# Strassen-like products in every other chunk pair of stage 1, and a reordered head

### What is the reference?

```python
qn = q / (np.linalg.norm(q, axis=1, keepdims=True) + 1e-06)
kn = k / (np.linalg.norm(k, axis=1, keepdims=True) + 1e-06)
s = kn.transpose(0, 2, 1) @ qn / tau          # 256 x 256
a = softmax(s)                                # rows, sum + 1e-9
x = v @ a
h = np.maximum(x @ w_in, 0.0)                 # 256 -> 2048
x = h * h @ w_out                             # 2048 -> 256
xn = x / np.sqrt(np.mean(x * x, axis=-1, keepdims=True) + 1e-06) * rms_g
g, val = xn @ w_gate, xn @ w_val              # 256 -> 1536, twice
out = (g / (1 + np.exp(-g))) * val @ w_out2   # 1536 -> 256
```

### What does the change do?

Stage 1 takes its short tile first. From the second tile on, the even chunk pairs of a tile are 2 x 2 block products with seven products of 256 columns (21 matmuls); the odd pairs stay whole (twelve matmuls of 512 columns) and are added into the banks that hold the sums. The accumulator of a tile is all four banks of `y_psum`, so there is one where there were two; ScalarE copies it out (2048 columns), and GpSimd adds up the four quarters before the norm. The square's sum goes through `bank[0]`, and chunk 12 waits until its root is taken. ScalarE makes the squares of an even pair, VectorE four sums of the quarters; both split three raw quarters and four sums into high and low parts. The seven products of stage 2 take the same form of sums, with single instead of double right operands. `w_out1` comes from the host as quadrants, and its sums are made on GpSimd in the head. The last pieces of `w_out2` are split at the end of stage 1. In the head the squares of q and k are added up in two instructions, four row groups are held back in place of three, and k's norms are rooted and inverted ahead of q's. `v` goes through one raw buffer instead of two.

The diff, cut to its core:

```diff
-HELD = 3
+HELD = 4
 LAG1, LAG2 = 3, 2
+LAG_PAIRS = 2
 BANKS = 4
...
+PAIRS1, PAIRS2 = F1 // 2, F2 // 2
+SEVENS1 = PAIRS1 // 2
...
+            def combine1(t):
+                m, n = m_copy, 3 * (t - 1)
+                pool.wait_ge(y_copied, t + 1)
+                pool.tensor_tensor(m[:, P6, :], m[:, P6, :], m[:, P1, :], ALU.add).then_inc(m_folded, 1)
+                pool.tensor_tensor(m[:, EIGHTH, :], m[:, EIGHTH, :], m[:, P5, :], ALU.add).then_inc(m_folded, 1)
+                finish_sums(n, 2, EIGHTH, x_stored, 16 * t)
...
+            def finish_sums(n, folded, last, stored, count):
+                m = m_copy
+                pool.wait_ge(m_folded, n + folded)
+                pool.tensor_tensor(m[:, P7:X + 1:X - P7, :], m[:, P7:P5 + 1:P5 - P7, :],
+                                   m[:, P6:P6 + 1, :].to_broadcast([P, 2, HALF_TILE]), ALU.add).then_inc(m_folded, 1)
+                pool.wait_ge(stored, count)
+                pool.wait_ge(m_folded, n + folded + 1)
+                pool.tensor_tensor(y_quarters[:, 1, :], m[:, X, :], m[:, P3, :], ALU.add).then_inc(y_combined, 1)
+                pool.tensor_tensor(y_quarters[:, 2, :], m[:, P7, :], m[:, P4, :], ALU.add).then_inc(y_combined, 1)
+                pool.tensor_tensor(y_quarters[:, 0:4:3, :], m[:, P1:P7 + 1, :], m[:, P2:last + 1:last - P2, :],
+                                   ALU.add).then_inc(y_combined, 1)
...
+            def relu(t, f, w=TILE):
+                act.wait_ge(pre_ready, F1 * t + f + 1)
                 act.activation(act_out[:, f % 2, 0:w], bank[f % BANKS][:, 0:w], ACT.Relu).then_inc(act_done, 1)
+            def square_high(t, f, slot, w=TILE):
+                act.wait_ge(act_done, F1 * t + f + 1)
+                act.activation(hidden_hi[:, slot, 0:w], act_out[:, f % 2, 0:w], ACT.Square).then_inc(hidden_hi_done, 1)
...
+            def raw_high(s, back):
+                if back:
+                    act.wait_ge(hidden_used, s - back + 1)
+                act.activation(right_hi[:, 0:RAW, :], right_raw[:, B11:B22 + 1:B21 - B11, :], ACT.Copy).then_inc(raw_hi_done, 1)
+            def sums_high(s, n, back):
+                if back:
+                    act.wait_ge(hidden_used, s - back + 2)
+                act.wait_ge(right_summed, 3 * (n + 1))
+                act.activation(right_hi[:, RAW:, :], right_sum[:, :, :], ACT.Copy).then_inc(hidden_hi_done, 2)
...
+            def m_out1(t):
                 act.wait_ge(hidden_used, F1 * (t + 1))
+                act.wait_ge(x_normalised, DC * t)
+                act.activation(m_copy[:, 0:X, :], m_psum[:, :, :], ACT.Copy).then_inc(y_copied, 1)
...
+            def seven_pair(t, p):
+                s, n = F1 * t + 2 * p, seven1(t, p)
+                for k in range(2):
+                    if known(t, 2) and p == 0:
+                        act.wait_ge(hidden_done, F1)
+                    else:
+                        before, f = (t, 2 * p - 2) if p > 0 else (t - 1, F1 - 2)
+                        act.wait_ge(hidden_done, whole_count(before, f + k) + 1)
+                    act.wait_ge(hidden_hi_done, s - 1 + k)
+                    relu(t, 2 * p + k)
+                act.wait_ge(act_done, s + 2)
+                if not (known(t, 2) and p == 0):
+                    act.wait_ge(right_summed, 3 * n)
+                    act.wait_ge(raw_lo_done, n)
+                for k in range(2):
+                    raw = right_raw[:, B11:B12 + 1, :] if k == 0 else right_raw[:, B21:B22 + 1:B22 - B21, :]
+                    act.activation(raw, halves(act_out[:, k, :]), ACT.Square).then_inc(pair_squared, 1)
+                act.wait_ge(pair_squared, 2 * (n + 1))
+                raw_high(s, 4)
+                sums_high(s, n, 4)
+            def whole_pair(t, p):
+                s, n = F1 * t + 2 * p, seven1(t, p - 1)
+                for k in range(2):
+                    f = 2 * p + k
+                    act.wait_ge(pair_squared, 2 * n + k + 1)
+                    relu(t, f)
+                    if p == 5 and k == 1:
+                        root(t - 1, bank[0])
+                    if known(t, 2) and p < 4:
+                        act.wait_ge(hidden_used, F1)
+                    else:
+                        act.wait_ge(hidden_used, s + k - 7)
+                    square_high(t, f, (f // 4 * 2 + k) % SLOTS)
+            def tile1(t, buf):
+                for p in range(PAIRS1):
+                    if p == 4:
+                        ss_high(t - 1)
+                    if p % 2 == 0:
+                        seven_pair(t, p)
+                    else:
+                        whole_pair(t, p)
+                    if p == 1 and known(t, 2):
+                        y_out1()
+                    elif p == 1:
+                        m_out1(t - 1)
+                    if p == 2:
+                        y_square(t - 1)
+                    if p == 3:
+                        x_high(TILE, t + 1, 1 - buf)
...
             for i, (_, _, n) in enumerate(PARTS):
                 dve.wait_ge(qk_squared, i + 1)
-                if i > 0:
-                    dve.wait_ge(sq_summed, i)
-                dve.tensor_tensor(sq_sum[:, :, 0:n, :], sq_sum[:, :, 0:n, :], qk_sq[:, i % SQ_SLOTS, :, 0:n, :],
-                                  ALU.add).then_inc(sq_summed, 1)
-            dve.wait_ge(sq_summed, len(PARTS))
+                for j in range(2):
+                    if i > 0:
+                        dve.wait_ge(sq_summed, 2 * i + j - 1)
+                    dve.tensor_tensor(sq_sum[:, j, 0:n, :], sq_sum[:, j, 0:n, :], qk_sq[:, i % SQ_SLOTS, j, 0:n, :],
+                                      ALU.add).then_inc(sq_summed, 1)
+            dve.wait_ge(sq_summed, 2 * len(PARTS))
             dve.tensor_tensor(sq_sum[:, :, 0, :], sq_sum[:, :, 0, :], sq_sum[:, :, 1, :], ALU.add).then_inc(sq_folded, 1)
...
+            dve.wait_ge(k_norms_rooted, 1)
+            link(dve.tensor_scalar_add(k_norm[:, :], k_norm[:, :], NORM_EPS))
+            link(dve.reciprocal(k_rnorm[:, :], k_norm[:, :]))
+            dve.wait_ge(q_norms_rooted, 1)
             link(dve.tensor_scalar(q_norm[:, :], q_norm[:, :], NORM_EPS, tau_col[:, 0:1], ALU.add, ALU.mult))
             link(dve.reciprocal(q_rnorm[:, :], q_norm[:, :]))
-            dve.wait_ge(norms_rooted, 2)
-            link(dve.tensor_scalar_add(k_norm[:, :], k_norm[:, :], NORM_EPS))
-            link(dve.reciprocal(k_rnorm[:, :], k_norm[:, :]))
...
+            def first_sums(n):
+                raw = right_raw
+                dve.tensor_tensor(right_sum[:, T1:T3 + 1, :], raw[:, B12:B22 + 1:B22 - B12, :], raw[:, B11:B12 + 1, :],
+                                  ALU.subtract).then_inc(right_summed, 1)
+            def second_sum(n):
+                dve.wait_ge(right_summed, 3 * n + 1)
+                dve.tensor_tensor(right_sum[:, T2, :], right_raw[:, B22, :], right_sum[:, T1, :], ALU.subtract).then_inc(right_summed, 1)
+            def third_sum(n):
+                dve.wait_ge(right_summed, 3 * n + 2)
+                dve.tensor_tensor(right_sum[:, T4, :], right_raw[:, B21, :], right_sum[:, T2, :], ALU.subtract).then_inc(right_summed, 1)
+            def raw_low(n):
+                dve.wait_ge(raw_hi_done, n + 1)
+                dve.tensor_tensor(right_lo[:, 0:RAW, :], right_raw[:, B11:B22 + 1:B21 - B11, :],
+                                  f32(right_hi[:, 0:RAW, :]), ALU.subtract).then_inc(raw_lo_done, 1)
+            def sums_low(s):
+                dve.wait_ge(hidden_hi_done, s + 2)
+                dve.tensor_tensor(right_lo[:, RAW:, :], right_sum[:, :, :], f32(right_hi[:, RAW:, :]),
+                                  ALU.subtract).then_inc(hidden_lo_done, 2)
...
             def tile1(t):
+                for p in range(PAIRS1):
+                    s, n = F1 * t + 2 * p, seven1(t, p)
+                    if p % 2 == 0:
+                        dve.wait_ge(hidden_lo_done, s)
+                        dve.wait_ge(pair_squared, 2 * (n + 1))
+                        first_sums(n)
+                        second_sum(n)
+                        raw_low(n)
+                        third_sum(n)
+                    else:
+                        square1(t, 2 * p)
+                        sums_low(s - 2)
+                        square1(t, 2 * p + 1)
+                        for f in (2 * p, 2 * p + 1):
+                            whole_low(t, f, (f // 4 * 2 + f % 2) % SLOTS)
+                    if p in (5, 7):
+                        reciprocal_half(t - 1, p // 2 - 2)
...
                 if not known(s, BANKS):
-                    pe.wait_ge(hidden_lo_done, s - BANKS + 1)
-                up(bank[f % BANKS][:, 0:width(t)], (w1_hi, w1_lo), f, buf, width(t)).then_inc(pre_ready, 1)
+                    if known(s, F1 + BANKS) or f // 2 % 2 == 1:
+                        pe.wait_ge(hidden_lo_done, s - BANKS + 1)
+                    else:
+                        pe.wait_ge(act_done, s - BANKS + 1)
+                if f == 12 and not known(t, 1):
```

(191 more changed lines are left out.)

597 lines of the change are left out of this document (280 added, 317 removed).

### Where does the old version spend its time?

How to read it: one execution, slowest core, us unless ns; L and a number is a source line. 1 busy time by engine, 2 the same in 40 slices (tenths; PEclk the granted TensorE clock), 3 DMA queues, 4 the chain that set the end, 5 groups by cost and what they waited for, 6 DMA issues and landing times.

```text
span 1143.4 us, 15653 instructions
## 1 busy us (share of the span) xinstructions
PE 1138.0 (100%) x5706; PEld 980.6 (86%) x5706; DVE 716.9 (63%) x959; ACT 587.9 (51%) x858; POOL 300.2 (26%) x239
## 2 busy tenths in 40 slices
PE   9999999999999999999999999999999999999999
PEld 8788888888888888888988888888888888888898
DVE  6875666656556555556655766767666676766663
ACT  6765565555565654655644444434444444444443
POOL 0000563553342243243332121112211112111120
PEclk9999999999999999999999999999999999999999
DMA  9610022021011011011020201101011010100000
GB/s 365 253 59 1 1 79 79 1 79 38 1 37 38 1 37 37 0 33 36 3 92 1 69 1 37 38 1 37 0 37 37 0 37 0 37 32 0 19 1 33
DMA packets 21265, 48.10 MB, mean 42 GB/s; under 512 B 1888, under 2 KB 3936, under 8 KB 20832
## 3 DMA queue, kind: packets, MB, share of 16 engines
q1 hardware_dynamic: 20640, 46.93, 11.5%
q10 hardware_dynamic: 576, 0.52, 0.1%
HBM read 35.13 MB, written 12.32 MB: 41 GB/s over the span
## 4 chain that ended last, share of the span: by engine, by line
PE 99%; DVE 0%; ACT 0%; issue 0%; POOL 0%; ACTq 0%; POOLq 0%
PE bank L875 19%; PE bank L876 19%; PE bank L877 19%; PE y_psum L877 8%; PE y_psum L876 8%; PE y_psum L875 8%; PE y_psum L1033 4%; PE y_psum L1032 4%; PE y_psum L1031 4%; PE bank L882 3%; PE bank L887 0%; PE y_psum L1001 0%; DVE q_rnorm L711 0%; ACT y L602 0%; ACT expd L483 0%
## 5 line engine op out<-in xcount | busy, mean ns | idle before, releaser
L744 DVE SCALAR_TENSOR_TENSOR bank<-bank,act_out 128x512 f32<-128x512 f32 (+1 forms) x192 | 131.3, 684 | 198.5 <-ACT act_out L509 198.5
L509 ACT ACTIVATE act_out<-bank 128x512 f32<-128x512 f32 (+1 forms) x192 | 112.7, 587 | 172.0 <-PE bank L877 167.2
L875 PE MATMUL y_psum<-hidden_hi,wo_hi 128*128 128x512 f32 (+1 forms) x432 | 165.1, 382 | 0.0
L877 PE MATMUL y_psum<-hidden_hi,wo_lo 128*128 128x512 f32 (+1 forms) x432 | 165.1, 382 | 0.0
L876 PE MATMUL y_psum<-hidden_lo,wo_hi 128*128 128x512 f32 (+1 forms) x432 | 165.0, 382 | 0.0
L829 DVE TENSOR_TENSOR right_raw<-bank,act_out 128x512 f32<-128x512 f32 x120 | 82.8, 691 | 105.9 <-PE bank L877 92.7
L876 PE MATMUL bank<-x_lo,w_hi 128*128 128x512 f32 (+1 forms) x384 | 147.6, 385 | 0.0
L877 PE MATMUL bank<-x_hi,w_lo 128*128 128x512 f32 (+1 forms) x384 | 147.6, 384 | 0.0
L875 PE MATMUL bank<-x_hi,w_hi 128*128 128x512 f32 (+1 forms) x384 | 147.6, 384 | 0.0
L360 POOL TENSOR_TENSOR x_lo<-x_raw,x_hi 128x512 fp32r<-128x512 f32 (+1 forms) x48 | 65.7, 1388 | 300.8 <-ACT x_hi L479 300.8
L748 DVE TENSOR_TENSOR hidden_lo<-bank,hidden_hi 128x512 fp32r<-128x512 f32 (+1 forms) x192 | 130.6, 680 | 7.9 <-DVE bank L744 0.4
(11 more groups left out here) (136 smaller groups left out, 2193.0 us busy)
## 6 DMA issues: line engine op xcount, KB each, us to landing
x_raw<-vT SPq DMA_DIRECT2D x11, 512.0 KB, 4.3
normalised_x<-y SPq DMA_DIRECT2D x11, 512.0 KB, 3.0
x_raw<-normalised_x SPq DMA_DIRECT2D x11, 512.0 KB, 4.1
outT<-y SPq DMA_DIRECT2D x11, 512.0 KB, 3.0
qk_raw<-q SPq DMA_DIRECT2D x9, 512.0 KB, 8.7
qk_raw<-k SPq DMA_DIRECT2D x9, 512.0 KB, 10.0
win_raw<-w_in SPq DMA_DIRECT2D x4, 512.0 KB, 11.0
qk_raw<-w_out SPq DMA_DIRECT2D x2, 1024.0 KB, 12.4
```

Source lines behind the costliest of these rows:

```text
L509: act.activation(act_out[:, f % 2, 0:w], bank[f % BANKS][:, 0:w], ACT.Relu).then_inc(act_done, 1)
L744: dve.scalar_tensor_tensor(out=pre, in0=pre, scalar=0.0, in1=act_out[:, f % 2, 0:w], op0=ALU.max, op1=ALU.mult).then_inc(hidden_done, 1)
L875: pe.matmul(out, left[0], right[0], start=start, stop=False)
L877: return pe.matmul(out, left[1], right[0], start=False, stop=stop)
```

### How long did it take before?

| | before |
|---|---|
| median of 3 runs | 1145.4 us (1145.26 to 1145.42) |
| the profiled execution's own time | 1145.22 us |
| its span in the trace | 1143.4 us |
| TensorE busy (matmuls) | 1138.0 us, 5706 matmuls |
| VectorE busy | 716.9 us, 959 instructions |
| ScalarE busy | 587.9 us, 858 instructions |
| GpSimd busy | 300.2 us, 239 instructions |
| granted TensorE clock | 1.00 of full speed |
| chain that ended last | TensorE 99% of the span |

### Faster or slower?

The edit cost 10.9% of the run time.

The kernel after takes 1270.8 us (median of 4 runs, 1266.5 to 1275.1) against 1145.3 us before: ratio 1.1095, interval 1.1079 to 1.1111. That is 125.5 us slower, where 1152 us were forecast.

A forecast was written before the change was run, and what follows sets the result against it. TensorE was taken to bound the kernel (busy 1138.0 of 1143.4 us). Sum: 1145.4 - 9.9 (products) + 11 x 1.5 (waits for the root) = 1152 us, range 1136 to 1164.

The forecast's parts named there:

- seven products save 0.9 us a tile: Stage 1, TensorE: seven products in 4 pairs of 11 tiles save 44 x 0.225 = 9.9 us, 0.9 us a tile.
- the root of the norm would come too late for the up-product of chunk 12: Stage 1: ScalarE done at 23.1 us, TensorE there after 21.6; each tile stands about 1.5 us, at most 2.5.
- the price of a pair with seven products on ScalarE: Stage 1: two Relus, two squares (2.3 us), copy of 768, then copy of 1024 after VectorE's sums: about 6 us.
- The wait for the copy out of the single accumulator: Stage 1: a tile's stand rises from about 1.5 to at most 2.5 us if the normalising also delays this copy.
- The change of stages: Between stages 1 and 2: may take again what the head gives back, at most 1 us.
- The head's gain: Head of the kernel: gives back at most 1 us.

### Why was the prediction wrong?

The main cause of the measured 125.5 us: in stage 1 VectorE's sums and low parts for the seven products, which take both operands from SBUF, run against GpSimd's work on SBUF. They take 4.4 us a pair instead of 2.6, ScalarE stands behind them in program order, and TensorE then stands for ScalarE's root and copy and runs on at half its clock for some us. With GpSimd's work in stage 1 cut to a sixteenth of its width from the fourth tile on, and nothing else changed, the kernel took 1196.0 us instead of 1270.8, and a tile 44.28 us instead of 54.58 (43.75 in the kernel before). That is 74.8 of the 125.5 us. A second share is VectorE's order: with its third sum also made ahead of the low part of the raw quarters the kernel took 1169.5 us, another 26.5. The last 24.2 us lie in the main in the first tiles, whose GpSimd work was kept, and in the change of stages.

The Trainium skill, on the page "SBUF — State Buffer", section "Who interferes with whom", says that a VectorE instruction with two SBUF inputs contends with a GpSimd instruction that reads SBUF, and that one with at most one SBUF input, outside the two-port modes, does not. The trace agrees: the sum of 256 elements took 0.42 us beside an idle GpSimd and 1.51 beside a busy one, while the low part with one operand in PSUM kept its 0.68. No run changed where an operand lies, so that it is SBUF rests on this comparison.

Point by point:

- That seven products save 0.9 us a tile was about right: with GpSimd's work narrow and the third sum made earlier, TensorE waited for nothing over four tiles, and a tile took 43.03 us against 43.75, that is 0.7.
- That the root of the norm would come too late for the up-product of chunk 12 was right as a mechanism, and so was its place: ScalarE's line of two pairs with seven products, squares and copies. The size was not: 1.5 us a tile were forecast, 4.4 came (48.8 us in 11 waits). With GpSimd's work narrow the wait was 1.0 to 1.4 us in six of seven tiles, so the working was about right for undisturbed sums.
- The step that failed is the price of a pair with seven products on ScalarE, "about 6 us". In the tile from 482.40 to 536.98 us the two such pairs ahead of the root took 8.4 and 7.2 us (484.16 to 492.54, 499.09 to 506.33), where 5.4 and 6.0 were added up. The first sum, the second, the low part and the third were priced at 0.77, 0.42, 0.95 and 0.42 us, from stage 2 of the kernel before, where GpSimd was busy for some 17 us in 100. In stage 1 it has the norm, the low parts of x and now the sums of quarters to do, 255 us in 540, and the four took 1.13, 0.95, 1.34 and 1.00 us. ScalarE's wait for the last one was 3.5 us a pair; it is 1.6 with GpSimd out of the way.
- The wait for the copy out of the single accumulator was named, as the one us by which 1.5 might become 2.5. It took 2.6 us a tile by itself. With the third sum alone made one step earlier it fell from 25.7 to 2.5 us over the whole kernel, so it came from the same late sums, not from the single accumulator as such.
- The clock was left out. The sum counted a wait as its own length; here it cost more. The mean clock of stage 1 was 0.92 (150 to 690 us), which is, as an estimate, 540 x 0.08 = 43 us of work. On the page "TensorE: Matmul & The Clock Gate", section "HAM oscillation — how this bites in real kernels", the Trainium skill tells of a matmul kernel whose repeated waits bring the low clock back in every round. The trace agrees: in the kernel after the clock went to 0.50 at each of the eleven waits for the root.
- The change of stages was put at nothing or about one us. It cost 15.4: a wait of 7.2 us because the store of the last normalised tile comes late (ScalarE's copy of stage 2's first tile stands 6.9 us for it), a clock of 0.95 over 109.6 us (5.5), and smaller waits.
- The head's gain was bounded by one us; it was 0.3 (the first up-product of stage 1 starts at 59.90 us, 60.20 before).

The rival that the root itself, in TensorE's program, was the cost falls short: with it taken out the kernel took 1214.7 us, 56.1 less, and the waits for the copy and for VectorE's low parts rose from 30.1 to 44.3 us (35.0 + 3.1 + 6.2). Left open is what the first tiles and the change of stages would give with GpSimd's work moved rather than cut; no run moved it.

### What carries over to other kernels?

Price a VectorE step with two SBUF operands by rows of a stretch in which GpSimd is as busy as it will be, or look at the spread of its durations (0.41 to 1.51 us for one instruction here), not at its median. Where an engine works in program order, one wait for a neighbour's step delays all that stands behind it, and taking away the first place where TensorE meets that delay only shows the next one. A wait that comes back in every tile can be charged twice, by its length and by the clock behind it: 4.2 and 2.5 us of waits in a tile cost another 4.9 us here, while a wait of 1.0 us in a tile cost no clock.

### What did the runs show of the hardware?

- Both sides pay: GpSimd's 512-wide product of y and the inverse took 1.29 us each time in stage 1 of the kernel before, and 1.47 to 1.89 us (mean 1.68, 18 products between 204 and 645 us) after, where VectorE's sums ran beside it.
- What the clock does behind a wait is not settled by the length of the wait. Behind a wait of 1.0 us (the root, with GpSimd's work narrow, no matmul starts between 507.17 and 508.60 us) the clock stayed at 1.00 over the next six us; behind one of 2.5 us it was 0.54 over the next 3.7 us, behind one of 4.2 us 0.50 over the next six. But with the root taken out of TensorE's program, a wait of 3.1 us was followed by a clock of 1.00 over six us, and one of 3.9 us by 0.50 (544.47 to 550.47 and 495.61 to 501.61 us, each from the end of its wait).
- At the low clock the matmuls of 256 columns started 0.21 us apart in place of 0.12, those of 512 columns 0.43 in place of 0.23.
